# Attention and two mixers on one core: second queries turned later, U read once, preparation of the second batch's first tile in parts

## The chip, the cores and the metric

The kernel is one program on one core of a Trainium2 chip. The metric is the device time of that core in microseconds (us). All engines below are those of the one core: TensorE (PE), VectorE (DVE), ScalarE (ACT), GpSimd (POOL) and the DMA queue that SyncE (SP) issues on.

## The reference, cut to what matters

```python
# attention: batch 2, 8 heads, 768 positions, 64 per head; 4 sink keys, window 128
scores = (q @ k.T) / 8
keep = (key position < 4) | (0 <= query position - key position < 128)
a = exp(where(keep, scores, -1e9) - max);  a = a / (sum(a) + 1e-9);  x = a @ v      # x: [2, 768, 512]
# first mixer: U [768, 32], V [32, 768], w_ch1 [512, 2048], w_ch2 [2048, 512]
u = x + (x.T @ U @ V).T;   x = u + relu(u @ w_ch1) @ w_ch2
# second mixer: w_tok1 [768, 256], w_tok2 [256, 768], w_ch1 [512, 1536], w_ch2 [1536, 512]
u = x + (relu(x.T @ w_tok1) @ w_tok2).T;   out = u + relu(u @ w_ch1) @ w_ch2
```

Everything is float32. The kernel gets float32 accuracy out of the array's reduced format (fp32r) by splitting operands into a high part (a cast) and a low part (the value less its cast), and multiplying high by high, high by low and low by high.

## The kernel before, in words

The positions are cut into tiles of 128: tiles 0 to 5 are batch 0, tiles 6 to 11 batch 1. A *unit* u is one head of one tile: T = u // 8, h = u % 8. `attention(b)` (L65 to L105) writes the order of the steps of each unit into one list, `plan`. Every engine walks through the same `plan` and does its own part of each step, in order, so a step that is moved in the plan moves on all engines at once, and whatever stands behind a waiting instruction in the plan waits with it on that engine.

The steps of a unit in batch 0, by engine:

- `qT T` and `kT T`: PE turns the tile's queries or keys with four transposes (L1430); ACT copies the turned queries, scaled, into `q_full` (L944) or the keys into `k_full` (L953). Both are parts of `uT_full`. They stand ahead of the scores of heads 0 and 2 of the tile before.
- `qsplit T`: DVE casts the queries (L1126, `q_hi`); POOL makes the low part (`q_both`: L563 for tiles 1 to 5; L559, two instructions of 64 partitions, from tile 6 on). From tile 6 on, DVE also moves the queries to the other 64 partitions with two casts (L1130, `q_both`).
- `ksplit T` and `ksplit_odd T`: DVE casts the keys in two halves (L1146 and L1150, `k_hi`), POOL makes the low halves (`key_low`, L574). For tile 6, both casts stand in `ksplit`, and ACT copies both halves to the other partitions in that same step (L967).
- `scores u`: PE, three matmuls into one of three banks (L1453); DVE adds the mask and takes the row maximum (L1172, `masked` and `neg_max`); ACT takes the exponent (L919, `probs`); POOL copies the four sink probabilities (L853, `p_sink`).
- `probsT u-2`: PE transposes the probabilities (L1463); DVE (even heads, L1191) or ACT (odd heads, L986) copies them to SBUF (`probs_T`). `pv u-4`: PE multiplies them with v (L1483).
- `sinksT T`: PE turns `p_sink` (L1471), ACT and DVE split it (L995, L1195). `sinkpv T` adds the sinks' part (L1492), with `v_sink`, which holds the sink rows of v: ACT and DVE split it out of `sink_raw` (a part of `o_stage`), which DMAs fill. For batch 0 DVE's cast of it is at L1106, ahead of the mask of unit 8, and its low part at L1110, ahead of that of unit 10.
- `xnat T`: DVE divides by the sums (L1207). `down`: PE multiplies x with U (L1517); `U3_sb` holds U three times side by side and is filled by three DMAs (L734).

Transposes and turned keys share two PSUM banks in turn; a step may use its bank only when the step before last in that order has been copied out. At the very start PE runs idle transposes of the identity: eight ahead of `qT 0`, six ahead of `qT 1`, two ahead of the first scores (`BUSY_BEFORE`, L182; `keep_busy`, L1415).

The order of batch 0 around the change, as lines:

```python
now, sinks = now + sinks, []                                          # L78: sinksT first
(turned if b else now).extend([("qT", T + 1)] if h == 0 else ...)     # L80: ahead of the scores
now += scores + turned + pv + probsT + sinks + behind                 # L97
```

Batch 1's attention runs between the steps of batch 0's first mixer. From some 75 us on the matmuls of the mixers fill PE.

Of the kernel before, what the change touches and what calls it, by code (L numbers as in the profile page):

```python
# [5 lines left out]
def attention_then_two_mixers(  # L6
# [31 lines left out]
    B, H, S, D = q.shape  # L38
    DM = H * D
    P = 128  # L40
    assert WINDOW == P and DM == 4 * P and D == 64 and N_SINK == 4
    NQ = S // P
# [6 lines left out]
    RANK = moe_U.shape[1]  # L49
# [15 lines left out]
    def attention(b):  # L65
# [4 lines left out]
        for u in range(lo, hi + LAG_V):  # L70
            T, h = divmod(u, H)
            now, scores, turned, probsT, pv, behind = [], [], [], [], [], []
# [6 lines left out]
            if u < hi and T + 1 < NTILES:  # L79
                (turned if b else now).extend([("qT", T + 1)] if h == 0 else  # L80
                                              [("kT", T + 1), ("qsplit", T + 1)] if h == (2, 3)[b] else [])
                if h == (4 if 0 < T < NQ else 5):
                    (behind if b else now).append(("ksplit", T + 1))
                if h == (6, 7)[b]:
                    now.append(("ksplit_odd", T + 1))
# [96 lines left out]
    BUSY_BEFORE = {("qT", 0): 8, ("qT", 1): 6, ("scores", 0): 2}  # L182
# [132 lines left out]
    with ExitStack() as ctx:  # L315
# [3 lines left out]
        def sem(name):  # L319
            return ctx.enter_context(nc.semaphore(name))  # L320
# [100 lines left out]
        U_loaded = sem("U_loaded")  # L421
        V_loaded = sem("V_loaded")
# [159 lines left out]
        def keys_high(T, e):  # L582

            return 2 * (T - 1) + e + 1 if T < NQ else 2 * (NQ - 1) + T - NQ + 1
# [92 lines left out]
        def _(sp):  # L677
# [55 lines left out]
            for n in range(3):  # L733
                sp.dma_start(U3_sb[:, :, n * RANK:(n + 1) * RANK],  # L734
                             moe_U.rearrange("(t p) r -> p t r", p=P)).then_inc(U_loaded, 16)
# [51 lines left out]
        def _(pool):  # L787
# [34 lines left out]
            for s in plan:  # L822
                if s == ("scores", H + 7):
# [81 lines left out]
        def _(act):  # L905
# [20 lines left out]
            for s in plan:  # L926
# [34 lines left out]
                elif s[0] == "ksplit" and s[1] >= NQ:  # L961
# [3 lines left out]
                    for e in range(2):  # L965
                        src = list(key_parts(k_hi, T))[e][0]
                        last = nc.scalar.activation(k_hi[(1 - e) * D:(2 - e) * D, :, e, T % 3, 0:P], src, ACT.Copy)  # L967
                    last.then_inc(k_moved, 1)
# [118 lines left out]
        def _(dve):  # L1087
# [12 lines left out]

            every = slice(0, P)
            stored = 0
            for s in plan:
                if s == ("scores", 8):
                    dve.wait_ge(vsink_copied, 32)
                    nc.vector.tensor_copy(v_sink[:, 0, :], sink_raw[:, 0, :]).then_inc(vsink_high, 1)  # L1106
                elif s == ("scores", 10):
                    dve.wait_ge(vsink_high, 1)
                    part = v_sink[2 * HS:3 * HS, 0, :]
                    nc.vector.tensor_tensor(part, sink_raw[2 * HS:3 * HS, 0, :], part.bitcast(f32),  # L1110
                                            ALU.subtract).then_inc(vsink_split, 1)
# [8 lines left out]
                elif s[0] == "qsplit":  # L1120
# [6 lines left out]
                    if T >= NQ:  # L1127
                        for e in range(2):
                            rows, there = slice(e * D, (e + 1) * D), slice((1 - e) * D, (2 - e) * D)
                            moved = nc.vector.tensor_copy(q_both[there, T % 2, :, e, :], q_full[rows])  # L1130
                        moved.then_inc(q_moved, 1)
# [5 lines left out]
                elif s[0] == "ksplit":  # L1137
# [7 lines left out]
                    for src, dst, _, _ in list(key_parts(k_hi, T))[0:1 if T < NQ else 2]:  # L1145
                        last = nc.vector.tensor_copy(dst, src)  # L1146
                    last.then_inc(k_high, 1)
                elif s[0] == "ksplit_odd" and s[1] < NQ:
# [72 lines left out]
                elif s[0] == "usplit":  # L1221
                    dve.wait_ge(U_loaded, 48)
# [138 lines left out]
        def _(pe):  # L1361
# [56 lines left out]
            for s in plan:  # L1418
# [75 lines left out]
                elif s[0] == "down" and s[1] == 1:  # L1494
                    _, layer, b, t = s
                    use = (s[:3], 0)
                    if t == 0:
                        pe.wait_ge(U_loaded, 48)
                        m_free(use)
# [196 lines left out]
```

## Time and profile before

| | |
|---|---|
| time, median of 3 runs | 623.8 us (623.78 to 624.27) |
| the profiled execution's own time | 624.31 us |
| its span | 622.3 us |
| PE busy | 613.0 us (99%), 3462 matmuls |
| DVE / ACT / POOL busy | 350.1 (56%) / 323.0 (52%) / 402.5 (65%) us |
| chain that ended last, by engine | PE 92%, POOL 2%, DVE 2%, ACT 1%, issue 1%, DMA 1% |
| granted TensorE clock | 1.00 in all 40 slices |
| DMA | mean 105 GB/s |

Times inside the profile are counted from the start of the span. "Busy" of PE is modelled and does not mean that PE is at its peak. The chain that ended last is followed back from the last instruction: where it lies on PE, PE was the limit.

### The profile page before, as it was taken

What the parts mean: (1) busy time and instruction counts of PE and PEld (TensorE: products, weight loads), DVE (VectorE), ACT (ScalarE), POOL (GpSimd) and SP (SyncE); (2) the same over time, 40 slices, a digit from 0 to 9 for tenths busy, and PEclk for the clock granted to TensorE, in tenths of its full rate; (3) what the DMA queues carried; (4) which work ended last, traced back from release to release, by engine and by line L of the source; (5) the groups of instructions that cost most, each with busy time, mean ns of one, the idle gap of its engine ahead of it and who ended that gap; (6) DMA issues with size and microseconds to landing.
All of it is one profiled execution on the core that took longest, in us unless ns stands there. A gap on an engine that the chain in (4) does not pass through costs nothing.

```text
span 622.3 us, 10353 instructions
## 1 busy us (share of the span) xinstructions
PE 613.0 (99%) x3462; PEld 554.3 (89%) x3462; DVE 350.1 (56%) x756; ACT 323.0 (52%) x728; POOL 402.5 (65%) x425
## 2 busy tenths in 40 slices
PE   8999999999999999999999999999999999999997
PEld 6899799999999989999999888899998888999986
DVE  6777655464464646866566621685766227665411
ACT  5677665655645555645445344554453437454321
POOL 7776488887978684656656654666575537566352
PEclk9999999999999999999999999999999999999999
DMA  8573345354335334333232333323323433421151
GB/s 162 124 168 82 89 109 131 102 120 120 85 102 168 88 105 132 84 102 86 75 112 86 119 96 100 111 83 93 94 84 119 137 101 85 152 85 41 47 163 72
DMA packets 88467, 65.59 MB, mean 105 GB/s; under 512 B 43040, under 2 KB 72480, under 8 KB 88416
## 3 DMA queue, kind: packets, MB, share of 16 engines
q1 hardware_dynamic: 88416, 64.95, 38.2%
q8 instruction: 28, 0.46, 0.3%
q14 instruction: 23, 0.19, 0.1%
HBM read 61.52 MB, written 3.15 MB: 104 GB/s over the span
## 4 chain that ended last, share of the span: by engine, by line
PE 92%; POOL 2%; DVE 2%; ACT 1%; issue 1%; DMA 1%; SPq 0%; DVEq 0%; ACTq 0%; POOLq 0%
PE bank L1666 34%; PE bank L1407 23%; PE bank L1632 11%; PE bank L1483 5%; PE bank L1453 4%; PE bank L1591 3%; PE bank L1536 3%; PE bank L1463 2%; PE bank L1430 2%; PE bank L1562 1%; POOL w_lo L899 1%; PE bank L1517 1%; PE bank L1658 1%; DMA k_nat<-in_k_dram 1%; DVE b_lo L1276 1%
## 5 line engine op out<-in xcount | busy, mean ns | idle before, releaser
L899 POOL TENSOR_TENSOR w_lo<-w_raw,w_hi 128x512 fp32r<-128x512 f32 (+1 forms) x158 | 210.6, 1340 | 136.0 <-ACT w_hi L935 135.0
L935 ACT ACTIVATE w_hi<-w_raw 128x512 fp32r<-128x512 f32 (+1 forms) x158 | 96.6, 618 | 54.0 <-PE bank L1666 35.9
L1666 PE MATMUL bank<-w_hi,hid_hi 128*128 128x512 f32 x216 | 86.4, 400 | 0.0
L1666 PE MATMUL bank<-w_hi,hid_lo 128*128 128x512 f32 x216 | 85.0, 394 | 0.0
L1666 PE MATMUL bank<-w_lo,hid_hi 128*128 128x512 f32 x216 | 84.8, 393 | 0.0
L919 ACT ACTIVATE probs<-masked,neg_max 128x264 f32<-128x264 f32 (+1 forms) x96 | 47.7, 497 | 59.6 <-DVE neg_max L1172 58.9
L1666 PE MATMUL bank<-w_hi,y_hid 128*128 128x512 f32 x216 | 71.0, 394 | 0.2
L1172 DVE CUSTOM_DVE_ANT_0 masked<-bank,masks 128x264 f32<-128x264 f32 (+1 forms) x96 | 38.8, 405 | 28.0 <-PE bank L1453 25.1
L1483 PE MATMUL bank<-v_nat,probs_T 128*128 128x64 f32 x352 | 50.6, 262 | 0.3 <-ACT probs_T L986 0.2
L1483 PEld LDWEIGHTS bank<-v_nat,probs_T 128*128 128x128 f32 x352 | 47.9, 190 | 1.6 <-ACT probs_T L986 0.9
L1666 PEld LDWEIGHTS bank<-w_hi,y_hid 128*128 128x128 f32 x216 | 40.5, 188 | 9.5 <-POOL w_lo L899 1.5
L1666 PEld LDWEIGHTS bank<-w_hi,hid_lo 128*128 128x128 f32 x216 | 40.5, 188 | 8.9
L1407 PE MATMUL bank<-b_hi,a_hi_even 128*128 128x384 f32 x140 | 47.2, 337 | 0.1
L1407 PE MATMUL bank<-b_hi,a_lo_even 128*128 128x384 f32 x140 | 47.1, 336 | 0.0
L1407 PE MATMUL bank<-b_hi,a_lo_odd 128*128 128x384 f32 x140 | 47.0, 336 | 0.0
L1407 PE MATMUL bank<-b_hi,a_hi_odd 128*128 128x384 f32 x140 | 47.0, 335 | 0.0
L1407 PE MATMUL bank<-b_lo,a_hi_even 128*128 128x384 f32 x140 | 46.9, 335 | 0.0
L1407 PE MATMUL bank<-b_lo,a_hi_odd 128*128 128x384 f32 x140 | 46.9, 335 | 0.0
L1666 PEld LDWEIGHTS bank<-w_lo,hid_hi 128*128 128x128 f32 x216 | 40.7, 188 | 6.7
L1666 PEld LDWEIGHTS bank<-w_hi,hid_hi 128*128 128x128 f32 x216 | 40.7, 189 | 6.6
L1632 PE MATMUL bank<-uT_hi,w_hi 128*128 128x384 f32 x128 | 45.4, 354 | 0.2 <-POOL w_lo L899 0.2
L1632 PE MATMUL bank<-uT_hi,w_lo 128*128 128x384 f32 x128 | 43.2, 338 | 0.0
(181 smaller groups left out, 1495.7 us busy)
## 6 DMA issues: line engine op xcount, KB each, us to landing
w_raw<-in_moe_w_ch_dram SPq DMA_DIRECT2D x144, 256.0 KB, 2.8
w_raw<-in_moe_w_ch_dram SPq DMA_DIRECT2D x20, 512.0 KB, 3.5
q_nat<-in_q_dram SPq DMA_DIRECT2D x12, 256.0 KB, 3.2
k_nat<-in_k_dram SPq DMA_DIRECT2D x12, 256.0 KB, 4.0
v_nat<-in_v_dram SPq DMA_DIRECT2D x12, 256.0 KB, 4.0
out_dram<-o_stage SPq DMA_DIRECT2D x11, 256.0 KB, 3.4
w_raw<-in_moe_w_tok_dram SPq DMA_DIRECT2D x6, 256.0 KB, 2.7
w_raw<-in_moe_w_tok_dram SPq DMA_DIRECT2D x8, 192.0 KB, 2.3
```

The source lines that it names most:

```text
L899: nc.gpsimd.tensor_tensor(w_lo[:, split % NW, 0:n], w_raw[:, split % NR, 0:n], w_hi[:, split % NW, 0:n].bitcast(f32), ALU.subtract) \
L919: nc.scalar.activation(probs[:, u % 4, 0:n], masked[:, u % 3, 0:n], ACT.Exp, bias=neg_max[:, u % (2 * H):u % (2 * H) + 1], scale=-1.0, acc ...
L935: nc.scalar.activation(w_hi[:, split % NW, 0:n], w_raw[:, split % NR, 0:n], ACT.Copy) \
L1172: nc.vector.tensor_tensor_reduce(out=masked[:, u % 3, 0:n], in0=s_slots(u)[0][:, 0:n], in1=masks[:, mask_of(T), 0:n], scale=1.0, scalar=3. ...
L1407: last = mm(bank[:, 0:HALF], w[at % 2][:, a, k, :], u[:, b_part, k, :], start=(first and n == 0), stop=(n == 5), skip_group_check=True)
L1430: last = nc.tensor.transpose(qk_bank(s)[:, p * P:(p + 1) * P], nat[:, T % 2, p * P:(p + 1) * P], ident[:, :])
L1453: last = mm(bank[:, 0:width(T)], queries, keys(ks, T, h // 2, h % 2), start=(n == 0), stop=(n == len(passes) - 1))
L1483: last = mm(o_bank(T)[:, h * D:(h + 1) * D], probs_T[:, u % 2, j * P:(j + 1) * P], v_nat[:, tile % 3, h * D:(h + 1) * D], start=(h == 0 an ...
L1536: last = mm(m_tile(use)[:, :], w[:, slot, cols], x[:, t % 2, :], start=(t == 0 and n == 0), stop=(t == NQ - 1 and n == 2), skip_group_chec ...
L1591: last = mm(m_tile((s[:4], d))[:, 0:HALF], tok[:, g, rows], w[:, slot, 0:HALF], start=False, stop=(g == KG - 1 and n == 2), skip_group_che ...
L1632: last = mm(m_tile(use)[:, 0:HALF], w[:, slot, rows], u[:, kk, cols], start=(n == 0), stop=(n == 3 * KD - 1))
L1666: last = mm(m_tile(use)[:, :], stationary, w[:, slot, :], start=False, stop=(final and n == 2), skip_group_check=True)
```

## The change

In batch 0, `qT 1` is put behind the first scores of unit 0 instead of ahead of them, and `BUSY_BEFORE` becomes eight idle transposes ahead of `qT 0` and six ahead of the first scores. U is read once by one DMA; POOL copies it twice on chip, ahead of its `p_sink` copy of unit 10, and PE waits for these copies. DVE's cast of the sink rows goes from ahead of the mask of unit 8 to ahead of that of unit 9. For tile 6, DVE's two moves of the queries leave `qsplit` (unit 42) for a step `qmove` of their own in unit 43, ahead of its scores and behind `sinksT 4`; the second cast of the keys on DVE and the second copy of the keys on ACT leave `ksplit` (unit 44) for `ksplit_odd` (unit 46).

```diff
--- before.py
+++ after.py
@@ -77,10 +77,12 @@
             if b == 0:
                 now, sinks = now + sinks, []
             if u < hi and T + 1 < NTILES:
-                (turned if b else now).extend([("qT", T + 1)] if h == 0 else
+                (turned if b or u == 0 else now).extend([("qT", T + 1)] if h == 0 else
                                               [("kT", T + 1), ("qsplit", T + 1)] if h == (2, 3)[b] else [])
                 if h == (4 if 0 < T < NQ else 5):
                     (behind if b else now).append(("ksplit", T + 1))
+                if b == 0 and h == 3 and T + 1 == NQ:
+                    now.append(("qmove", NQ))
                 if h == (6, 7)[b]:
                     now.append(("ksplit_odd", T + 1))
             if u < hi:
@@ -179,7 +181,7 @@
         return steps
 
 
-    BUSY_BEFORE = {("qT", 0): 8, ("qT", 1): 6, ("scores", 0): 2}
+    BUSY_BEFORE = {("qT", 0): 8, ("scores", 0): 6}
     first, second, prepared = attention(0), attention(1), preparation(1, 1)
     at = first[-1].index(("sinkpv", NQ - 1))
     scores_a, scores_b = second.pop(0), second.pop(0)
@@ -419,6 +421,7 @@
         vsink_split = sem("vsink_split")
         psinkT_high = sem("psinkT_high")
         U_loaded = sem("U_loaded")
+        U_repeated = sem("U_repeated")
         V_loaded = sem("V_loaded")
         V_high = sem("V_high")
         V_split = sem("V_split")
@@ -581,7 +584,7 @@
 
         def keys_high(T, e):
 
-            return 2 * (T - 1) + e + 1 if T < NQ else 2 * (NQ - 1) + T - NQ + 1
+            return 2 * (T - 1) + e + 1 if T <= NQ else NQ + T
 
         def s_slots(u):
 
@@ -730,9 +733,7 @@
             sp.wait_ge(vsink_loaded, 16 * H)
             for n in range(1, 3):
                 sp.dma_start(sink_raw[HS * n:HS * (n + 1)], sink_raw[0:HS]).then_inc(vsink_copied, 16)
-            for n in range(3):
-                sp.dma_start(U3_sb[:, :, n * RANK:(n + 1) * RANK],
-                             moe_U.rearrange("(t p) r -> p t r", p=P)).then_inc(U_loaded, 16)
+            sp.dma_start(U3_sb[:, :, 0:RANK], moe_U.rearrange("(t p) r -> p t r", p=P)).then_inc(U_loaded, 16)
             loaded = 0
             stores, stored = [], 0
 
@@ -820,6 +821,11 @@
 
             split = copied = 0
             for s in plan:
+                if s == ("scores", H + 2):
+                    pool.wait_ge(U_loaded, 16)
+                    for n in (1, 2):
+                        nc.gpsimd.tensor_copy(U3_sb[:, :, n * RANK:(n + 1) * RANK], U3_sb[:, :, 0:RANK]) \
+                          .then_inc(U_repeated, 1)
                 if s == ("scores", H + 7):
                     pool.wait_ge(vsink_second, 1)
                     pool.wait_ge(vsink_split, 1)
@@ -958,14 +964,15 @@
                     for src, dst, sinks, sink_dst in key_parts(k_hi, 0):
                         nc.scalar.activation(sink_dst, sinks, ACT.Copy)
                         nc.scalar.activation(dst, src, ACT.Copy).then_inc(k_first_high, 1)
-                elif s[0] == "ksplit" and s[1] >= NQ:
+                elif s[0] == "ksplit" and s[1] >= NQ or s == ("ksplit_odd", NQ):
                     T = s[1]
                     act.wait_ge(k_copied, T)
                     act.wait_ge(scores_ready, H * (T - 1))
-                    for e in range(2):
+                    for e in ((0, 1) if T > NQ else (0,) if s[0] == "ksplit" else (1,)):
                         src = list(key_parts(k_hi, T))[e][0]
                         last = nc.scalar.activation(k_hi[(1 - e) * D:(2 - e) * D, :, e, T % 3, 0:P], src, ACT.Copy)
-                    last.then_inc(k_moved, 1)
+                    if e:
+                        last.then_inc(k_moved, 1)
                 elif s[0] == "ksinks":
                     act.wait_ge(scores_ready, H * NQ)
                     for e in range(2):
@@ -1098,10 +1105,16 @@
                 else:
                     nc.vector.tensor_tensor(dst, src, hi.bitcast(f32), ALU.subtract).then_inc(m_drained, 1)
 
+            def move_queries(T):
+                for e in range(2):
+                    rows, there = slice(e * D, (e + 1) * D), slice((1 - e) * D, (2 - e) * D)
+                    moved = nc.vector.tensor_copy(q_both[there, T % 2, :, e, :], q_full[rows])
+                moved.then_inc(q_moved, 1)
+
             every = slice(0, P)
             stored = 0
             for s in plan:
-                if s == ("scores", 8):
+                if s == ("scores", 9):
                     dve.wait_ge(vsink_copied, 32)
                     nc.vector.tensor_copy(v_sink[:, 0, :], sink_raw[:, 0, :]).then_inc(vsink_high, 1)
                 elif s == ("scores", 10):
@@ -1124,11 +1137,10 @@
                     if T >= 2:
                         dve.wait_ge(scores_ready, H * (T - 1))
                     nc.vector.tensor_copy(q_hi[:, T % 2, :, :], q_full).then_inc(q_high, 1)
-                    if T >= NQ:
-                        for e in range(2):
-                            rows, there = slice(e * D, (e + 1) * D), slice((1 - e) * D, (2 - e) * D)
-                            moved = nc.vector.tensor_copy(q_both[there, T % 2, :, e, :], q_full[rows])
-                        moved.then_inc(q_moved, 1)
+                    if T > NQ:
+                        move_queries(T)
+                elif s[0] == "qmove":
+                    move_queries(s[1])
                 elif s == ("ksplit", 0):
                     dve.wait_ge(klo_zeroed, 2)
                     for e in range(2):
@@ -1142,10 +1154,10 @@
                         dve.wait_ge(khi_zeroed, 2)
                     if T >= 2:
                         dve.wait_ge(scores_ready, H * (T - 1))
-                    for src, dst, _, _ in list(key_parts(k_hi, T))[0:1 if T < NQ else 2]:
+                    for src, dst, _, _ in list(key_parts(k_hi, T))[0:1 if T <= NQ else 2]:
                         last = nc.vector.tensor_copy(dst, src)
                     last.then_inc(k_high, 1)
-                elif s[0] == "ksplit_odd" and s[1] < NQ:
+                elif s[0] == "ksplit_odd" and s[1] <= NQ:
                     src, dst, _, _ = list(key_parts(k_hi, s[1]))[1]
                     nc.vector.tensor_copy(dst, src).then_inc(k_high, 1)
                 elif s[0] == "ksinks":
@@ -1219,7 +1231,7 @@
                             nc.vector.tensor_tensor(low4[rows, cols], m_tile(key)[rows, cols],
                                                     low4[rows, cols].bitcast(f32), ALU.subtract).then_inc(done, 1)
                 elif s[0] == "usplit":
-                    dve.wait_ge(U_loaded, 48)
+                    dve.wait_ge(U_loaded, 16)
                     for n, (part, ts) in enumerate(zip(U4_parts, (slice(0, KD), slice(KD, NQ)))):
                         dve.wait_ge(u_high, n + 1)
                         nc.vector.tensor_tensor(part[:, :, 3 * RANK:4 * RANK], U3_sb[:, ts, 0:RANK],
@@ -1495,7 +1507,7 @@
                     _, layer, b, t = s
                     use = (s[:3], 0)
                     if t == 0:
-                        pe.wait_ge(U_loaded, 48)
+                        pe.wait_ge(U_repeated, 2)
                         m_free(use)
                     if b:
                         if t == 0:
```

## Rows read from the trace of the kernel before

**Rows 1.** Windows: length, busy of PE, PEld, DVE, ACT, POOL; clock, DMA share, GB/s
```profile
0.00:17.00 17.00, 13.16 (x81) 11.29 (x81) 10.55 (x31) 8.56 (x28) 13.34 (x34) 1.00 0.86 160
...
17.00:60.00 43.00, 42.91 (x351) 39.26 (x351) 32.15 (x115) 31.53 (x105) 29.73 (x58) 1.00 0.54 120
...
60.00:75.00 15.00, 13.94 (x100) 11.80 (x100) 10.42 (x37) 9.54 (x31) 8.62 (x13) 1.00 0.53 123
```

**Rows 2.** Timeline of the start, PE and DVE: start us, us, engine, line, op
```profile
7.74 0.80 DVE L574 TENSOR_TENSOR k_lo<-bank,k_hi 64x48 fp32r<-64x48 f32 x2 [0.99 <-ACT k_hi L960]
...
8.12 0.71 PEld L1430 LDWEIGHTS bank<-ident,q_nat 128*128 128x128 f32 x4 [0.40 <-DMA q_nat<-in_q_dram]
...
8.13 1.11 PE L1430 MATMUL bank<-ident,q_nat 128*128 128x128 f32 x4
...
9.28 0.31 PE L1453 MATMUL bank<-k_hi,q_hi 128*128 128x132 f32 x1
...
9.98 0.62 PE L1430 MATMUL bank<-ident,k_nat 128*128 128x128 f32 x4
```

**Rows 3.** Timeline, the chain from the first mask to tile 1's second head
```profile
9.96 0.30 DVE L1172 CUSTOM_DVE_ANT_0 masked<-bank,masks 128x132 f32<-128x132 f32 x1 [0.57 <-PE bank L1453]
...
11.09 0.57 ACT L953 ACTIVATE uT_full<-bank 128x512 f32<-128x512 f32 x1
...
11.81 0.30 PE L1463 MATMUL bank<-ident,probs 128*128 128x128 f32 x1 [0.34 <-ACT uT_full L953]
...
13.66 1.55 POOL L574 TENSOR_TENSOR k_lo<-uT_full,k_hi 64x512 fp32r<-64x512 f32 x1
...
15.60 1.27 POOL L574 TENSOR_TENSOR k_lo<-uT_full,k_hi 64x512 fp32r<-64x512 f32 x1
...
16.93 0.39 PE L1453 MATMUL bank<-k_hi,q_hi 128*128 128x264 f32 x1 [0.73 <-POOL k_lo L574]
```

**Rows 4.** Timeline around the cast of the sink rows, DVE and PE's weight loads
```profile
16.26 0.90 DVE L1106 CAST v_sink<-o_stage 96x512 fp32r<-96x512 f32 x1 [1.43 <-DMA o_stage<-o_stage]
...
17.43 0.28 DVE L1191 COPY probs_T<-bank 128x128 f32<-128x128 f32 x1
...
17.82 0.42 PEld L1430 LDWEIGHTS bank<-ident,k_nat 128*128 128x128 f32 x4 [0.18 <-issue]
```

**Rows 5.** Timeline of SP's issues of U and of POOL's copies; line L835 by itself
```profile
12.49 1.84 SPq L734 DMA_DIRECT2D U_sb<-in_moe_U_dram  x3
...
21.87 0.20 POOL L853 COPY p_sink<-probs 128x12 f32<-128x12 f32 x1 [1.14 <-ACT probs L919]
...
L835 POOL CAST V_sb<-o_stage x2: 512/512/512, 36.7 to 38.6; 128x384 fp32r<-128x384 f32 x2
```

**Rows 6.** Timeline of units 42 to 46, all engines
```profile
58.90 0.86 DVE L1130 CAST q_both<-uT_full 64x512 fp32r<-64x512 f32 x2
...
60.97 1.27 POOL L559 TENSOR_TENSOR q_both<-uT_full,q_hi 64x512 fp32r<-64x512 f32 x1
...
61.07 0.28 DVE L1195 TENSOR_TENSOR p_sinkT<-bank,p_sinkT 32x128 fp32r<-32x128 f32 x1 [0.50 <-ACT p_sinkT L995]
...
61.38 0.43 DVE L1172 CUSTOM_DVE_ANT_0 masked<-bank,masks 128x264 f32<-128x264 f32 x1
...
61.74 0.78 DVE L1146 CAST k_hi<-uT_full 64x512 fp32r<-64x512 f32 x1
...
61.86 0.52 ACT L919 ACTIVATE probs<-masked,neg_max 128x264 f32<-128x264 f32 x1 [0.73 <-DVE neg_max L1172]
...
62.76 1.27 ACT L967 ACTIVATE k_hi<-uT_full 64x512 fp32r<-64x512 f32 x2
...
62.79 0.66 PE L1483 MATMUL bank<-v_nat,probs_T 128*128 128x64 f32 x4
...
64.72 0.44 PE L1463 MATMUL bank<-ident,probs 128*128 128x128 f32 x2 [0.19 <-ACT probs L919]
...
65.06 1.10 PE L1517 MATMUL bank<-x_nat,U_sb 128*96 128x512 f32 x2
```

## What the change will do: the prediction on record

> **What bounds the kernel now.** I read the windows first. Up to 17 us PE is busy 13.16 of 17.00 us, from 17 to 60 us 42.91 of 43.00, from 60 to 75 us 13.94 of 15.00 [rows 1]. After that the chain that ended last lies on PE with few breaks. So PE's order is the time, and an edit can win only where PE stands still: at the start (3.8 us) and in the passage from attention to the mixer (1.1 us). All edits lie in these two places or just behind the first. Then I read the timeline and followed the chain of waits.
>
> At the start, PE's last standstill ends at 16.93 us, released by the low part of tile 1's second key half on POOL [rows 3]. The two low parts run at 13.66 and 15.60 and only one sink copy lies between, so that end depends on when the first could begin: when head 4's probabilities were there. Head 4's scores stood behind a transpose at 11.81, which waited for ACT's copy of the turned keys (11.09, 0.57 us), which runs behind the probabilities of head 1 [rows 3]. In the passage, PE loses most ahead of the probability transpose at 64.72; its releaser is ACT, which just before had made both key copies (62.76, 1.27 us) [rows 6].
>
> **Second queries behind the first score.** Removed: two idle transposes, and four transposes of queries ahead of the first scores. Before, these waited for their DMA until 8.12, took 1.11 us, and the first scores ran at 9.28 [rows 2]. Now the first scores wait for the first pair of low keys on DVE: 7.74 + 0.80 = 8.54 [rows 2]. They run at about 8.6, 0.7 us earlier. DVE goes on with a second pair of the same length until 9.4, so the first mask moves from 9.96 [rows 3] to about 9.5. But ACT's scaled copy of the queries, which ran in ACT's idle time before, now stands between the first two exponents. It lasts what the keys' copy does, 0.57 us [rows 3], and so takes back those 0.46 us: head 1's exponent, ACT's copy of the keys, the transpose at 11.81 and head 4 stay where they were. The cast of the queries on DVE is now behind head 1's mask as before and delays the masks of heads 2 and 3 by some 0.3 us, for which PE does not wait, since it stands at 11.81 anyway. I take 0. Bounds: -0.46, if the whole gain got through to POOL; +0.35, if POOL's and DVE's order at 13.66 turned out unluckily (POOL's 1.55 there against 1.27 at 15.60 [rows 3] shows that 0.28 hangs on who comes first).
>
> **Sink cast a head later.** DVE waited 1.43 us for the DMA of the sink rows and cast until 17.16, with the mask of unit 8 and the copy of head 6's probabilities (17.43) behind it [rows 4]. PE's turned keys for tile 2 need that copy's bank; their weight load stood idle 0.18 at 17.82 [rows 4]. With mask and copy ahead of the cast, the 0.18 goes. The cast now holds up only unit 9's mask, whose scores PE begins at 16.93 anyway [rows 3], 0.6 us before they are done. What is late next is ACT's copy of tile 2's keys, which the sink transpose of unit 11 needs, and that follows unit 9, not unit 8. So part is given back: -0.1, between -0.2 and 0.
>
> **U once.** SP issues one DMA where it issued three in 1.84 us [rows 5], so tile 3's queries and keys are issued 1.2 us sooner; no engine waits for those. POOL gets two casts of 192 elements. A cast of 384 takes 0.51 and a sink copy of 36 elements 0.20 [rows 5], so about 0.35 each, 0.7 in all, behind POOL's low queries of tile 2 and ahead of the sink copy of unit 10. POOL idles 1.14 before the copy at 21.87 [rows 5], which covers them; PE multiplies with U only in unit 14. Cost 0. Without that cover, 0.7 us would go into the low keys of tile 2, which have half a tile of room. I give -0.1 to +0.1.
>
> **Preparation of tile 6.** Removed from unit 42: two moves of the queries on DVE, 0.86 us [rows 6]. They made unit 42's mask late, but PE had no wait there. They come back in unit 43, behind the sinks' low part (61.07) and ahead of unit 43's mask (61.38) [rows 6]. DVE idled 0.50 ahead of the former [rows 6], so it may come forward by 0.3, and the moves are issued at about 61.1. There POOL is in its second instruction of tile 6's low queries, 60.97 to 62.24 [rows 6]. How a DVE cast fares beside that is to be read twice: the key cast issued at 61.74 took 0.78 and ended at 62.52, 0.28 after POOL's instruction [rows 6]; the sink cast ended at 17.16, 0.29 after POOL's low keys, 15.60 + 1.27 = 16.87 [rows 3, 4]. Alone such a cast takes 0.43 (half of 0.86). So the first move ends near 62.5, the second near 62.95, and unit 43's mask starts at about 63.0 instead of 61.38: 1.6 us late. The Trainium skill says in "SBUF — State Buffer", Who interferes with whom, that a DVE copy or cast in its two-port mode and a GpSimd instruction take a shared pair of ports in turn, and whichever comes later is blocked in full. Taken word for word that gives 62.24 + 0.43 for the first move and 63.1 for the mask. The two rows put the end of such a cast 0.15 us sooner, and the sum goes by them.
>
> Behind that mask are ACT's exponent of unit 43 and its copy of head 41's transposed probabilities, and PE waits for the latter at 62.79 [rows 6], right behind it already. From mask to exponent it is 61.86 - 61.38 = 0.48, then 0.52 for the exponent and some 0.4 for the copy: PE's product starts at about 64.4, 1.6 us late. From there to the transpose that was at 64.72 PE has 1.4 us of its own work in a row (two products of 0.4, a head's scores 0.37, a transpose pair 0.23), so it comes at 65.8 instead, 1.05 us late. On ACT only half of the 1.27 of key copies [rows 6] is left ahead of unit 44's exponent; it is done at 65.5, in time. So the stall at 64.72 goes, and a larger one stands at 62.79. About 0.15 comes back, because the product with U at 65.06 started a little after PE was free [rows 6]. The second cast and copy of the keys, in unit 46, lie beside that product (1.10 us [rows 6]) and the end of POOL's low keys. Sum for the part: +0.9.
>
> Bounds: with moves of 0.43 each and no blocking, unit 43's mask comes at 62.0 and PE's product at 63.4, and after 1.4 us PE is where it was: 0. If neither unit 43's mask nor unit 44's exponent were late, PE would win all that it stood still before 64.72, 0.45 (62.79 + 1.4 = 64.2 with rounding). Upper bound 1.05. I take +0.9, since both casts beside POOL behaved alike.
>
> **Sum.** 0 - 0.1 + 0 + 0.9 = +0.8 us. The profiled execution took 624.31 us (span 622.3, 2.0 around it) and would become 625.1; it lies 0.5 above the median of 623.8, so for the median I say **624.6**. 0.2% is 1.25 us, about what a measurement of this kernel can tell from no change; the forecast is inside that.
>
> **Rivals.**
>
> *The moves are not blocked, or come early enough (chance 0.22).* Then unit 43 is barely late and halving ACT's key copies gives back the 0.45 at 64.72: with the sink cast, 623.8 - 0.45 - 0.1 = 623.3. For it: DVE idles 0.50 in unit 43, and ACT's 1.27 was what ended the last wait. Against: the step stands behind that idle time, not in it.
>
> *The start really gains (0.10).* The first scores are 0.7 us earlier; if 0.46 of it reaches POOL's low keys, 624.1, or 622.8 together with the rival before. Against it: ACT's order, above.
>
> *PE's clock comes later, slower than before (0.13).* The granted clock reads 1.00 in every window [rows 1], yet four query transposes took 1.11 us at 8.13 and four key transposes 0.62 at 9.98 [rows 2]: up to some 9.2 us the array ran at the lower level, 1.2 GHz, then at 2.4, after PE had worked from 5.7 us on with one break of 0.2. Now PE stands still from about 8.0 to 8.6, waiting for DVE. If the rise comes only after scores 2, then from 8.6 on it has three heads of scores (my estimate: 0.33 each at the upper level, as 9.28 and 9.98 with two heads between show [rows 2], and 0.66 at the lower) and two sets of four transposes (estimate 0.9 each, from the 1.11): done at 12.3 instead of 10.7. Of the 1.6 us, the 0.34 of waiting at 11.81 [rows 3] and what ACT's lateness hid are won back, and 1.2 stays: 624.6 + 1.2 = 625.8. It decides if the rise falls behind 10 us. The Trainium skill, "TensorE: Matmul & The Clock Gate", Part 1, says that the slow clock is the default and that sustained activity releases it. By that rule a break ahead of the rise can cost, and fewer idle transposes speak against this change; against the rival, PE still works most of that stretch.
>
> **How the numbers follow.** The forecast has 0.55; its own range is from 623.6 (no blocking) to 625.1 (623.8 + 1.05 + 0.35 - 0.1). The range that leaves out at most 2 in 10 reaches from 623.1, which takes in the better preparation, to 625.6, which takes in the forecast with every bound and half of the clock rival: 623.1 to 625.6. Slower by over 0.2% (above 625.05): the clock rival and about a fifth of the forecast, 0.24. Faster (below 622.55): only if both winning rivals meet and more, 0.05. The rest, 0.71, is within.
>
> **What the profile after would show.** Start: first scores at about 8.6, first mask at 9.5, ACT's query copy between two exponents, tile 1's second low keys still ending near 16.9. PE's idle 0.18 ahead of tile 2's keys gone. POOL's two copies of some 0.35 in what was idle time. In the passage: the first query move near 0.8 to 1.4 us long, unit 43's mask near 63.0, PE idle about 1 us ahead of a product with v near 64.4, no wait ahead of the transpose that follows unit 46's scores. I am wrong if the moves take 0.43 each, if unit 43's mask comes before 62, if POOL's low keys of tile 1 end before 16.5 or after 17.4, or if the transposes behind the first scores still take 1.1 us past 10 us.

## The result, and the profile after

The changed kernel takes 625.51 us (median of 14 runs), the kernel before 623.82 (14 runs beside it): a ratio of 1.0029, 95% interval 1.0018 to 1.0039. It is slower by 0.29%, where the prediction called anything up to 0.2% no change; the interval is clear of 1, and its lower end, 0.18%, lies just under that line. The range 623.1 to 625.6 held the time; the forecast of +0.8 us, called no change, did not: the measured difference is +1.69 us.

The single times say more than the median. The kernel before lies between 623.35 and 624.60. The changed one has six runs from 624.80 to 625.08, six from 625.48 to 626.45, and two at 627.98 and 627.99. The profiled execution is one of these two (span 626.0, 2.0 around it), 2.5 us above its median, so its rows show the change at its worst, and one of its costs, the late clock below, is larger in them than in most runs.

The windows of the profile after, columns as in [rows 1]:

```profile
0.00:17.00 17.00, 14.24 (x67) 13.08 (x68) 10.62 (x28) 7.50 (x23) 12.38 (x33) 1.00 0.93 175
...
17.00:60.00 43.00, 42.92 (x340) 39.67 (x341) 30.45 (x110) 30.95 (x105) 30.27 (x58) 1.00 0.48 109
...
60.00:75.00 15.00, 13.38 (x108) 11.79 (x107) 11.44 (x37) 9.97 (x32) 8.97 (x14) 1.00 0.36 88
```

In the first 17 us PE is busy longer (14.24 against 13.16 us [rows 1]) and has fewer matmuls: 67 instead of 81. From 60 to 75 us it is busy 0.56 us less. These are the two places to look at.

**The start.** The timeline of the profile after; the first row is the turning of tile 0's keys, the last the first product with U.

```profile
5.28 1.12 PE L1442 MATMUL bank<-ident,k_nat 128*128 128x128 f32 x4
...
7.29 1.65 DVE L577 TENSOR_TENSOR k_lo<-bank,k_hi 64x48 fp32r<-64x48 f32 x4 [0.55 <-ACT k_hi L966]
...
8.24 0.45 PE L1465 MATMUL bank<-k_hi,q_hi 128*128 128x132 f32 x1 [0.56 <-DVE k_lo L577]
...
8.91 1.07 PE L1442 MATMUL bank<-ident,q_nat 128*128 128x128 f32 x4
...
9.27 0.29 DVE L1184 CUSTOM_DVE_ANT_0 masked<-bank,masks 128x132 f32<-128x132 f32 x1 [0.33 <-POOL masks L807]
...
19.90 0.42 PE L1465 MATMUL bank<-k_hi,q_both 128*128 128x264 f32 x1
...
21.39 0.28 PE L1465 MATMUL bank<-k_hi,q_both 128*128 128x264 f32 x1
...
26.60 1.02 PE L1529 MATMUL bank<-x_nat,U_sb 128*96 128x512 f32 x2
```

The same two ends in the kernel before:

```profile
5.73 1.12 PE L1430 MATMUL bank<-ident,k_nat 128*128 128x128 f32 x4 [0.43 <-DMA k_nat<-in_k_dram]
...
23.84 1.02 PE L1517 MATMUL bank<-x_nat,U_sb 128*96 128x512 f32 x2
```

The first scores start at 8.24, behind 0.56 us in which PE waits for DVE's low keys, and 1.04 us sooner than before [rows 2]; 0.45 of that is only that tile 0's keys came sooner from memory. The first mask is at 9.27 instead of 9.96 [rows 3]. So far it is as foretold. But the four query transposes behind the scores take 1.07 us, and a matmul of scores (low keys, or moved queries) still takes 0.42 at 19.90, and 0.28 only at 21.39. Before, the scores' matmuls took 0.28 from 9.5 us on. By these durations the array ran at its lower level (1.2 GHz) up to between 20 and 21 us, 11 us longer. The granted clock reads 1.00 in these windows too, in both kernels, so at the start only the durations tell the level. The first product with U comes at 26.60, 2.76 us late; measured from the turn of tile 0's keys, 21.32 instead of 18.11, 3.2 us late.

**The passage.** Units 42 to 46 of the profile after:

```profile
62.30 2.63 POOL L562 TENSOR_TENSOR q_both<-uT_full,q_hi 64x512 fp32r<-64x512 f32 x2
...
63.52 0.28 DVE L1207 TENSOR_TENSOR p_sinkT<-bank,p_sinkT 32x128 fp32r<-32x128 f32 x1 [0.23 <-ACT p_sinkT L1002]
...
63.84 1.81 DVE L1111 CAST q_both<-uT_full 64x512 fp32r<-64x512 f32 x2
...
65.67 0.43 DVE L1184 CUSTOM_DVE_ANT_0 masked<-bank,masks 128x264 f32<-128x264 f32 x1
...
66.15 0.51 ACT L925 ACTIVATE probs<-masked,neg_max 128x264 f32<-128x264 f32 x1 [2.56 <-DVE neg_max L1184]
...
67.08 0.66 PE L1495 MATMUL bank<-v_nat,probs_T 128*128 128x64 f32 x4 [1.41 <-ACT probs_T L993]
...
68.79 1.02 PE L1529 MATMUL bank<-x_nat,U_sb 128*96 128x512 f32 x2
```

The two query moves on DVE take 1.81 us together, from 63.84 to 65.65, where POOL's two low-queries instructions run back to back from 62.30 to 64.93. Only the first move is long: asked for by itself, it takes 1.37 us, from 63.84 to 65.21, 0.28 after the end of POOL's second instruction (which began at 63.65, so ahead of it), and the second move takes 0.42. Unit 43's mask starts 2.15 us after the sinks' low part; before it was 0.31 [rows 6]. ACT stands 2.56 us for that mask, and PE 1.41 us for ACT's copy of head 41. The wait of 0.19 for ACT's exponent at a probability transpose behind it [rows 6] is gone. Between the product with U of unit 14 and this one at 68.79 lie 42.19 us; before it was 65.06 - 23.84 = 41.22. The passage costs 0.97 us.

**U.** POOL's two copies take 0.34 each, as foretold, and nobody waits for them:

```profile
L827 POOL COPY U_sb<-U_sb x2: 339/341/343, 23.3 to 23.6; 128x192 f32<-128x192 f32 x2
```

### The profile page after: what moved, and what is told of

The parts are those of the page before. It is cut to its first block, busy times and chain, and to the rows that moved or that the text cites. A ratio compares the mean times of both kernels' runs of the same rounds, so it can differ in the third digit from the quotient of the medians.

```text
span 626.0 us, 10350 instructions
## 1 busy us (share of the span) xinstructions
PE 616.6 (98%) x3460; PEld 559.0 (89%) x3460; DVE 351.7 (56%) x756; ACT 323.6 (52%) x728; POOL 402.8 (64%) x427
## 4 chain that ended last, share of the span: by engine, by line
PE 94%; DVE 2%; POOL 2%; ACT 1%; issue 1%; DMA 1%; DVEq 0%; ACTq 0%
PE bank L1678 34%; PE bank L1419 23%; PE bank L1644 11%; PE bank L1495 6%; PE bank L1465 5%; PE bank L1603 3%; PE bank L1548 3%; PE bank L1475 3%; PE bank L1442 2%; PE bank L1574 1%; POOL w_lo L905 1%; PE bank L1529 1%; PE bank L1670 1%; DVE b_lo L1288 1%; DMA q_nat<-in_q_dram 1%
## 5 line engine op out<-in xcount | busy, mean ns | idle before, releaser
L1495 PEld LDWEIGHTS bank<-v_nat,probs_T 128*128 128x128 f32 x352 | 49.3, 195 | 2.9 <-ACT probs_T L993 2.2
```

The lines of the kernel that those rows point to most:

```text
L1495: last = mm(o_bank(T)[:, h * D:(h + 1) * D], probs_T[:, u % 2, j * P:(j + 1) * P], v_nat[:, tile % 3, h * D:(h + 1) * D], start=(h == 0 an ...
```

## The experiments

Two theories stood after this. *Two costs*: the moves behind POOL cost about 1.0 us in every run, and PE's break ahead of the first scores lets the clock rise late in some runs. *One cost*: either of the two is everything. All comparisons below are against the kernel before on the same chip, run beside them: 35 runs with a median of 623.64 for x1 to x4, 35 with 624.21 for x5 to x8, 27 with 624.09 for x9 to x11. The ratios and intervals are those of the comparison, and can differ a little from the quotient of the two medians.

**x1, the preparation put back.** The changed kernel with `qmove` removed from the plan, and `qsplit`, `ksplit` and `ksplit_odd` of tile 6 as before.

> The changed kernel with tile 6's preparation put back as it was before (moves in unit 42, both key casts and copies in unit 44); start, sink cast and U as changed. Two-cost theory (a fixed 1.0 us from the moves behind POOL, and a clock that rises late in some executions only because of PE's break ahead of the first scores): the lowest run comes down to about 623.8, the median to 624.5, and a spread of over 1 us stays. Rival, all of the loss is tile 6's preparation: median 623.7, spread 0.8 as before.

Measured: 624.49 (12 runs, 623.57 to 627.28), ratio 1.0016, interval 1.0002 to 1.0030. Four runs from 623.57 to 623.74 lie at the kernel before, three from 626.81 to 627.28 lie over 3 us above. In its profiled run, of 625.08, the last slow scores matmul is at 12.09, so that the array rose here in a third place; the first product with U is at 24.84, 18.97 us after the turn of tile 0's keys, which is 0.86 later than before (18.11):

```profile
5.87 1.11 PE L1434 MATMUL bank<-ident,k_nat 128*128 128x128 f32 x4 [1.03 <-DMA k_nat<-in_k_dram]
...
12.09 0.42 PE L1457 MATMUL bank<-k_hi,q_both 128*128 128x132 f32 x1
...
24.84 1.02 PE L1521 MATMUL bank<-x_nat,U_sb 128*96 128x512 f32 x2
```

Without the preparation, the change costs nothing in the four lowest runs and over 3 us in the three highest. The spread belongs to the start. Part of it is no clock: in this run PE also waited 1.03 us for tile 0's keys from memory, where the kernel before waited 0.43.

**x2, the preparation alone.** The kernel before with the edits on tile 6 and nothing else, here cut to their main lines.

```diff
+                if b == 0 and h == 3 and T + 1 == NQ:
+                    now.append(("qmove", NQ))
...
-                    if T >= NQ:
+                    if T > NQ:
...
-                    for src, dst, _, _ in list(key_parts(k_hi, T))[0:1 if T < NQ else 2]:
+                    for src, dst, _, _ in list(key_parts(k_hi, T))[0:1 if T <= NQ else 2]:
...
-                    for e in range(2):
+                    for e in ((0, 1) if T > NQ else (0,) if s[0] == "ksplit" else (1,)):
```

> The kernel before with only tile 6's preparation changed. Two-cost theory: 624.8 median, all runs within 1 us, the two moves together 1.8 us long or so, PE idle 1 to 1.4 us ahead of the product with v of unit 45. Rival, the spread of the changed kernel comes from the preparation: runs up to 627. Rival, the preparation costs nothing and the start everything: 623.8.

Measured: 625.02 (11 runs, 624.07 to 625.48 and one at 626.95), ratio 1.0021, interval 1.0012 to 1.0030. The timeline has the same picture as the changed kernel's, with an array at its upper level from 9 us on:

```profile
23.46 1.02 PE L1525 MATMUL bank<-x_nat,U_sb 128*96 128x512 f32 x2
...
59.14 2.62 POOL L561 TENSOR_TENSOR q_both<-uT_full,q_hi 64x512 fp32r<-64x512 f32 x2
...
60.68 1.80 DVE L1107 CAST q_both<-uT_full 64x512 fp32r<-64x512 f32 x2
...
62.51 0.43 DVE L1180 CUSTOM_DVE_ANT_0 masked<-bank,masks 128x264 f32<-128x264 f32 x1
...
63.92 0.66 PE L1491 MATMUL bank<-v_nat,probs_T 128*128 128x64 f32 x4 [1.41 <-ACT probs_T L989]
...
65.61 1.02 PE L1525 MATMUL bank<-x_nat,U_sb 128*96 128x512 f32 x2
```

The moves take 1.80 us, the mask is at 62.51, PE idles 1.41. From the first product with U (23.46) to this one it is 42.15 us, against 41.22: 0.93 us. What the single run at 626.95 met is not shown; the kernel before, too, had three such runs among 97 (627.10 to 627.60), perhaps the same late clock.

**x3, the break closed.** The changed kernel with three more idle transposes.

```diff
-    BUSY_BEFORE = {("qT", 0): 8, ("scores", 0): 6}
+    BUSY_BEFORE = {("qT", 0): 8, ("scores", 0): 9}
```

> The changed kernel with nine idle transposes ahead of the first scores instead of six (3 x 0.22 us, to close the break of 0.56 us). Two-cost theory: PE works without a break into the first scores, its clock rises near 9.2 us in all or nearly all executions, median 624.8, spread under 1 us. Rival, the break is not what matters (the moved query transposes, or chance): spread and median stay at 625.5. If the fillers hold up the first scores: they start later than 8.6, without an effect on the end.

Measured: 624.79 (11 runs, 624.16 to 625.12), ratio 1.0017, interval 1.0008 to 1.0025. No run above 625.12.

```profile
6.32 1.83 PE L1427 MATMUL bank<-ident 128*128 128x128 f32 x9
...
8.37 0.30 PE L1465 MATMUL bank<-k_hi,q_hi 128*128 128x132 f32 x1 [0.22 <-DVE k_lo L577]
...
8.73 0.62 PE L1442 MATMUL bank<-ident,q_nat 128*128 128x128 f32 x4
...
23.58 1.06 PE L1529 MATMUL bank<-x_nat,U_sb 128*96 128x512 f32 x2
```

The break is 0.22 us instead of 0.56, the first scores' matmul takes 0.30 instead of 0.45, and the four query transposes 0.62 instead of 1.07. The nine idle transposes took 1.83 us; six took 1.49 at the lower level, so nine would have taken about 2.15 (estimate, 0.22 more each). The clock thus rose while they ran, ahead of the break; for the last of that time, from 7.68 to 8.24, the changed kernel had nothing for PE to do. The first product with U comes 23.58 - 5.41 = 18.17 us after the turn of the keys (its row starts at 5.41), and before it came 18.11 us after it. So with a clock that rises in time, the turn behind the first scores gains nothing and costs nothing, as the sum had it. What remains, 1.15 us by the medians, is the preparation. The interval overlaps with that of the changed kernel (1.0018 to 1.0039), so it is the spread that shows the effect of the break, more than the median.

**x6, the break alone.** The kernel before, its order untouched, with three idle transposes fewer.

```diff
-    BUSY_BEFORE = {("qT", 0): 8, ("qT", 1): 6, ("scores", 0): 2}
+    BUSY_BEFORE = {("qT", 0): 8, ("qT", 1): 3, ("scores", 0): 2}
```

> The kernel before with three idle transposes fewer ahead of the second query turn, nothing moved: the break ahead of it grows from 0.2 to about 0.85 us. If a break in this stretch is what makes the clock rise late in some executions: lowest runs at 623.3 to 623.8, median above 624, some runs at 625 to 628. Rival, it is the order of the turn and the scores: all runs at 623.6 as before.

Measured: 626.91 (12 runs, one at 625.20 and eleven from 626.65 to 627.22), ratio 1.0036, interval 1.0022 to 1.0050 (2.7 us by the medians).

```profile
7.72 1.12 PE L1430 MATMUL bank<-ident,q_nat 128*128 128x128 f32 x4 [0.65 <-DMA q_nat<-in_q_dram]
...
19.82 0.42 PE L1453 MATMUL bank<-k_hi,q_both 128*128 128x264 f32 x1
...
20.95 0.28 PE L1453 MATMUL bank<-k_lo,q_hi 128*128 128x264 f32 x1
...
26.52 1.02 PE L1517 MATMUL bank<-x_nat,U_sb 128*96 128x512 f32 x2
```

With a break of 0.65 us ahead of the second query turn the array rises at about 20 us in the profiled run (626.90), and eleven of the twelve times lie within 0.4 us of it. The cause of the late clock is shown: missing work of PE in this stretch, not the order of turn and scores. Why the changed kernel, with 0.56 us, has only two of 14 runs at the long time, and x1 (on another chip than x6) three of 12, is open. Without such a break the place of the rise moves too, but by less: in the profiled runs of x11 and x10 below, both with the old start, it is at about 8 and 10 us (the query turn at 7.50 in x11 takes 0.89, the scores in x10 take 0.41 at 9.91 and 0.27 at 10.27).

**x5, the moves in unit 44.** As x2, with `h == 4` in place of `h == 3`, so that the moves stand behind the first key cast.

> The kernel before with tile 6's preparation changed, but the two query moves one unit later still, in unit 44 behind the first key cast. If the cost is that the moves wait on DVE until POOL is through its second low-queries instruction and hold up unit 43's mask: that mask is back near 61.4 less whatever the start moved, the key cast waits for POOL as before (0.8 us), the moves take 0.43 each behind it, unit 44's mask is some 0.4 us later than before, and the median is 623.4 to 623.9. Rival, any move of the queries out of unit 42 costs 1 us because DVE has no room in these units: 624.8.

Measured: 626.21 (12 runs, 625.84 to 626.92), ratio 1.0031, interval 1.0022 to 1.0041. Worse, and against both expectations.

```profile
60.94 1.02 DVE L1154 CAST k_hi<-uT_full 64x512 fp32r<-64x512 f32 x1
...
61.99 1.86 DVE L1107 CAST q_both<-uT_full 64x512 fp32r<-64x512 f32 x2
...
62.29 1.28 POOL L576 TENSOR_TENSOR k_lo<-uT_full,k_hi 64x512 fp32r<-64x512 f32 x1
...
64.72 0.66 PE L1491 MATMUL bank<-v_nat,probs_T 128*128 128x64 f32 x4 [1.34 <-DVE probs_T L1199]
...
65.91 2.02 PE L1525 MATMUL bank<-x_nat,U_sb 128*96 128x512 f32 x2 [0.31 <-DVE x_nat L1215]
...
64.00:65.00 1.00, 0.28 (x3) 0.28 (x3) 1.00 (x6) 0.61 (x2) 0.00 (x0) 1.00 0.13 45
...
65.00:66.00 1.00, 0.69 (x7) 0.46 (x6) 0.94 (x4) 0.93 (x4) 0.39 (x2) 0.82 0.06 16
...
66.00:67.00 1.00, 1.00 (x3) 0.43 (x3) 0.97 (x4) 0.76 (x2) 0.61 (x1) 0.50 0.00 0
...
69.00:70.00 1.00, 1.00 (x10) 0.87 (x9) 0.07 (x2) 0.88 (x3) 0.23 (x2) 0.97 0.00 0
```

The key cast, behind an earlier mask, meets POOL's second low-queries instruction again and takes 1.02 us. Of the moves, the second is then caught by POOL's next instruction, the low keys from 62.29 to 63.57, and they take 1.86 us together. PE idles 1.34 us ahead of the product at 64.72 and 0.31 ahead of the product with U at 65.91. Here the record shows a fall (last but two columns): the granted clock goes from 1.00 to 0.50, that is from 2.4 to 1.2 GHz, inside the window from 65, and is back only in that from 69; the product with U takes 2.02 us instead of 1.10 [rows 6]. In the windows ahead of the fall and around it, from 63 to 66, PE has 0.38, 0.28 and 0.69 us of work. So a later place did not help because POOL's next instruction stood there, and the delay was followed by a clock fall on top: of the 2.0 us by the medians, the traces put 1.34 ahead of the product with U (65.91 - 23.35 = 42.56 us from the first one, against 41.22).

**x10 and x11, POOL's instructions made short.** x10 is x2, x11 the kernel before, both with POOL's low queries of tile 6 for one pair of heads only; the low part of the other three pairs is left out. Both also have one clearing of part of `q_both` on POOL, far ahead of these units (0.52 us at 44.94 in x11).

```diff
+                    ps = slice(0, 1 if T == NQ else PAIRS)
-                    eng.tensor_tensor(q_both[rows, T % 2, :, e, :], q_full[rows],
+                    eng.tensor_tensor(q_both[rows, T % 2, ps, e, :], q_full[rows, ps],
```

> The kernel before with tile 6's preparation changed, but POOL's two low-queries instructions of tile 6 handle one pair of heads instead of four (the low part of the other three pairs is left out). If the moves are long only because they wait for these instructions: the two moves take 0.86 together instead of 1.80, unit 43's mask comes 0.9 us sooner, PE's wait ahead of the product with v shrinks from 1.4 to some 0.5 us, and the median falls from 625.0 to 623.8 or less. Rival, the moves are long for another reason, or their place costs by itself: 1.8 long, 625.0.

> The kernel before with the same shortening of POOL's two instructions and nothing else (the low part of three pairs of tile 6's queries left out). Control for the run before: the first key cast takes 0.43 instead of 0.78, the median stays within 0.3 us of the kernel before.

Measured: x10 624.21 (11 runs, 623.29 to 624.72), ratio 1.0000, interval 0.9991 to 1.0009; x11 623.96 (11 runs, 623.01 to 624.50), ratio 0.9995, interval 0.9984 to 1.0006. The timeline of x10:

```profile
59.87 0.99 POOL L562 TENSOR_TENSOR q_both<-uT_full,q_hi 64x128 fp32r<-64x128 f32 x2
...
61.41 0.86 DVE L1111 CAST q_both<-uT_full 64x512 fp32r<-64x512 f32 x2
...
63.70 0.66 PE L1495 MATMUL bank<-v_nat,probs_T 128*128 128x64 f32 x4 [0.47 <-ACT probs_T L993]
```

POOL is done at 60.86, the moves at 61.41 take 0.86 us, exactly as in unit 42 before [rows 6], and PE idles 0.47 instead of 1.41. In x11 the two key casts take 0.85 together instead of 1.26. The moves were long because of POOL, and what the preparation cost in the sum came from that: x2 lost 1.4 us by the medians, x10 0.1, and between the products with U x10 has 65.41 - 24.20 = 41.21 us, what it was before. Their place in unit 43 is not free even so. x10 has the keys in parts as well, which by themselves save 0.61 in the trace (x4, next), and PE still idles 0.47: the short moves in unit 43 use that up.

**x4, the keys in parts only.** The kernel before with x2's edits on the keys; the moves stay in unit 42.

> The kernel before with only the second key cast on DVE and the second key copy on ACT put off to unit 46; the query moves stay in unit 42. If ACT's two copies in a row are what makes the probability transpose of unit 46 wait (0.45 us): 623.4, and that wait is gone. If the wait only passes on to the next: 623.8.

Measured: 623.25 (11 runs, 622.55 to 623.75 and one at 626.31), ratio 0.9995, interval 0.9984 to 1.0005. The median is 0.39 lower, as expected, but the interval holds no change.

```profile
62.31 0.63 ACT L967 ACTIVATE k_hi<-uT_full 64x512 fp32r<-64x512 f32 x1
...
63.42 0.55 PE L1484 MATMUL bank<-v_nat,probs_T 128*128 128x64 f32 x4
...
63.81 0.39 PE L1464 MATMUL bank<-ident,probs 128*128 128x128 f32 x2
...
64.04 1.06 PE L1518 MATMUL bank<-x_nat,U_sb 128*96 128x512 f32 x2
```

ACT makes one key copy (0.63) ahead of unit 44's exponent, and the transpose at 63.81 stands directly behind a product that began 0.39 before; it no longer waits. Between the products with U lie 64.04 - 23.43 = 40.61 us, 0.61 less than before. By the trace this part of the change was good by itself; by the times alone it is not shown.

**x7, U and the sink cast alone.** The kernel before with these two edits.

> The kernel before with only U read once and the sink cast a head later. By the prediction's terms 0 and -0.1: 623.5, PE's 0.2 us ahead of tile 2's keys gone. Rival, POOL's copies of U or the other order of the DMAs cost something behind the scenes: 623.9 or more.

Measured: 624.32 (12 runs, 623.50 to 624.54), ratio 0.9998, interval 0.9988 to 1.0008: no difference. The timeline shows the gain and its return:

```profile
17.43 0.47 PEld L1434 LDWEIGHTS bank<-ident,k_nat 128*128 128x128 f32 x4
...
18.84 0.41 PE L1467 MATMUL bank<-ident,probs 128*128 128x128 f32 x2 [0.17 <-ACT probs_T L990]
```

PE's weight loads for tile 2's keys no longer stand idle, and the turn of these keys starts 0.75 us after PE's first matmul behind its last standstill (17.53 - 16.78), where it was 0.92 (17.85 - 16.93). But at 18.84 PE now waits 0.17 us for ACT, ahead of a probability transpose. Counted as before, that transpose stands at 2.06 us against 2.07: all was given back there. The sink transpose is unchanged behind it, at 2.55 against 2.56; its weight load waits for POOL's sink copy 0.29 us, before 0.28.

**x8 and x9, the parts that cost nothing together.** x8 has the start as changed with nine idle transposes, the sink cast and U as changed, the keys in parts, the moves in unit 42. x9 is the same with the start as before.

> A version with what did not cost: start, sink cast and U as changed, nine idle transposes ahead of the first scores, the keys of tile 6 in parts, the query moves in unit 42 as before. If the terms add up (0 for the start, -0.1 for the cast, -0.4 for the keys in parts): 623.1, spread under 1 us, at or under the kernel before. Rival, the start alone costs even with a clock that rises in time: 623.8 or more.

> The combined version with the start as it was before (query turn ahead of the scores, six and two idle transposes): keys in parts, sink cast a head later, U read once. If the turn behind the first scores gains nothing and costs nothing once PE has no break: the same as the combined version, 0.3 to 0.7 us under the kernel before. If the turn gives something: slower than the combined version by more than 0.3 us.

Measured: x8 623.72 (12 runs, 623.17 to 623.98), ratio 0.9988, interval 0.9978 to 0.9998; x9 623.58 (11 runs, 622.84 to 623.92), ratio 0.9990, interval 0.9982 to 0.9999. Both are 0.5 us under the kernel before, with intervals just clear of 1, and alike: the turn behind the first scores adds nothing that can be seen. In x8's profiled run the nine idle transposes took 1.65 us, so the clock had risen within them, and the break of 0.40 us that followed it did no harm.

```profile
6.28 1.65 PE L1420 MATMUL bank<-ident 128*128 128x128 f32 x9
...
8.32 0.30 PE L1458 MATMUL bank<-k_hi,q_hi 128*128 128x132 f32 x1 [0.40 <-DVE k_lo L575]
```

x8 and x9 are a little faster than the kernel before.

## Why the prediction was right or wrong, point by point

- **Preparation of tile 6, +0.9: right by its mechanism, and by the traces in its size.** The product with U was late by 0.93 (x2) and 0.97 (the changed kernel) in the traces. The chain was the foretold one: moves behind POOL, unit 43's mask, ACT's exponent and copy of head 41, PE. The moves took 1.8 instead of the 1.85 of the sum, counted from 61.1; the first took nearly all of it, and its end lay 0.28 behind POOL's, as read from [rows 6]. In x2, PE's product was 1.5 us late, where the sum had 1.6. x10 shows the cause by taking it away, and its 41.21 us is the lower bound of the sum, 0 for moves of 0.43 each. By the medians the cost is 1.4 (interval 0.7 to 1.9), and 1.15 in x3; if it is more than the 0.9 of the traces, where the rest lies is not shown. The rival that the moves would find free time did not happen. Its second half, the 0.45 from ACT's halved key copies, exists: x4's trace shows 0.61.
- **Second queries behind the first score, 0: right given the clock.** First mask earlier, ACT's query copy in between, end unchanged: x3 has 18.17 us where before it was 18.11.
- **Sink cast, -0.1: slightly too good.** The 0.18 goes, and all of it comes back at a probability transpose that waits for ACT, one step ahead of the sink transpose that the prediction named (x7).
- **U, 0: right.** Two copies of 0.34 in idle time.
- **The clock: this step failed.** The sum has no term for it. The prediction had it as a rival with 0.13, as a thing that either happens or not, and as its argument against it: "PE still works most of that stretch". Both points were off. It is no either-or: it comes in a share of the executions, and in the median stands a part of it. Closing the break (x3) takes the loss by the medians from 1.69 us to 1.15, with overlapping intervals, and the highest run from 627.99 to 625.12. And its size was too small. The term assumed a rise "only after scores 2", at 12.3, for 1.2 us. x1's profiled run rose about there and had lost 0.86 us by the first product with U, so for that place 1.2 was enough; but the changed kernel's profiled run and x6's rose at 20 to 21 and had lost 3.2 and 3.1. The forecast of +0.8 was thus near the floor (the six lowest runs are 1.0 to 1.3 above the median before), and a distribution should have been laid over it: six runs lie 0.5 to 1.5 above the lowest group's and two 3. That this puts the median at +1.69 instead of +0.8 fits the runs; how much of the six middle runs is clock is not shown, since none of them was profiled.
- **The break before.** The prediction reads "one break of 0.2" ahead of the rise in the kernel before. PE's own rows have none there: its idle transposes end at 8.13, where the query turn starts (6.64 + 1.49), and only the weight load waits, 0.40 [rows 2]. Three idle transposes fewer (3 x 0.22) give x6's break of 0.65.
- **The signs of being wrong.** Two of four came, both from the late clock: POOL's low keys of tile 1 end at 17.94 in the changed kernel's profile, not by 17.4, and the key transposes behind the first scores still take 1.07 us at 10.32.
- **The two rules of the Trainium skill.** The Trainium skill says in "TensorE: Matmul & The Clock Gate", Part 1, that the slow clock is the default and sustained activity releases it. x6 agrees as far as less activity brought a late rise (626.91 us); the prediction weighed this too lightly. That PE then worked 11 us without a break at the lower level is not what one would expect from the rule. The Trainium skill's rule in "SBUF — State Buffer", Who interferes with whom, on the shared pair of ports agrees with the 1.81, 1.80 and 1.86 us of the moves against 0.86 in x10, but for the end: the blocked cast ends 0.28 us after POOL's instruction, where a cast alone takes 0.43.

## What to carry to other kernels

Idle instructions of PE ahead of the first real work were part of this schedule: if an edit takes some away or moves work behind a wait, look at what stands still in that stretch, and time the kernel often enough to see the spread, not only the median. A cast on DVE cost here what was left of POOL's instruction at that moment (1.37 us instead of 0.42); ahead of a step that others wait for, try it where POOL is idle, and look at what POOL starts next. Of a change in several parts, try each alone: here a good part was hidden by a bad one.

## What the runs showed that was not expected

- With a break of 0.6 us of PE at 8 us the rise of its clock came up to 11 us later, at 20 instead of 9 us, though PE was busy in every microsecond between (all windows from 9 to 21 us of the changed kernel's profile have PE at 1.00). I had expected it to rise about as early as before.
- The granted clock reads 1.00 at the start of every profile, while matmuls take 0.42 instead of 0.28. In x5, where a fall is on record, it reads 0.50.
- That fall (x5) came after a wait of 1.34 us on PE and in a second one of 0.31, in a stretch that was busy before. After single waits of 1.41 us in x2 and in the changed kernel the granted clock stayed at 1.00. What tells them apart is open.
